# Splitting the first expert of a routed mixture: one part while the last group is routed, constant row addresses, and output per 128 tokens in the last slot

**Profile.** One profiled execution on the slowest core, in us unless ns is written; L12 is line 12 of the kernel. 1 busy time (PEld: TensorE's weight loads), 2 busy tenths in 40 slices (PEclk: granted clock), 3 DMA queues, 4 the chain that ended last, 5 costly groups with the idle time before them and its releaser, 6 DMA issues.

```text
span 855.8 us, 18021 instructions
## 1 busy us (share of the span) xinstructions
PE 821.6 (96%) x7303; PEld 777.5 (91%) x7303; DVE 433.7 (51%) x1073; ACT 280.6 (33%) x560; POOL 379.7 (44%) x387
## 2 busy tenths in 40 slices
PE   6899999999999999999999999977999999999994
PEld 6799999999999999999999999976899999999993
DVE  6577565455464465455455351566846446446000
ACT  2344232233232232222232233513354354353341
POOL 4577356155255344445436423253262362362352
PEclk8899999999999999999999999997999999999998
DMA  9854122112213113202202200236545345343001
GB/s 278 271 180 121 39 77 86 40 62 82 59 48 97 58 47 97 58 34 89 81 29 80 86 20 10 74 106 218 158 138 176 115 131 182 109 130 113 24 23 37
DMA packets 78580, 82.64 MB, mean 97 GB/s; under 512 B 5698, under 2 KB 75783, under 8 KB 78496
## 3 DMA queue, kind: packets, MB, share of 16 engines
q1 hardware_dynamic: 67136, 62.09, 24.1%
q0 software_dynamic: 4064, 11.23, 3.5%
q10 hardware_dynamic: 7296, 8.15, 3.4%
HBM read 70.22 MB, written 12.01 MB: 96 GB/s over the span
## 4 chain that ended last, share of the span: by engine, by line
PE 86%; DVE 4%; issue 4%; DMA 2%; POOL 2%; ACT 1%; ACTq 1%; POOLq 0%; DVEq 0%
PE ps L1420 35%; PE ps L1441 17%; PE ps L1535 12%; PE ps L1518 12%; PE ps L1342 2%; DVE weights L1126 2%; PE ps L1365 2%; PE ps L1504 1%; PE ps L1373 1%; PE ps L1349 1%; PE ps L1544 1%; DMA k_in<-in_k 1%; DVE weights L1124 1%; PE ps L1379 1%; DMA weights_room<-routed 1%
## 5 line engine op out<-in xcount | busy, mean ns | idle before, releaser
L1420 PE MATMUL ps<-x_groups,weights 128*128 128x384 f32 x1728 | 316.3, 338 | 1.3 <-DVE x_groups L1023 0.8
L1420 PEld LDWEIGHTS ps<-x_groups,weights 128*128 128x128 f32 x1728 | 297.4, 188 | 3.6 <-issue 1.7
L637 POOL TENSOR_TENSOR hT<-gate,hT 128x384 fp32r<-128x384 f32 x96 | 104.6, 1092 | 129.2 <-ACT hT L768 124.9
L1441 PE MATMUL ps<-weights,hT 128*128 128x392 f32 x864 | 160.6, 344 | 0.0
L1441 PEld LDWEIGHTS ps<-weights,hT 128*128 128x128 f32 x864 | 152.6, 188 | 0.4
L716 POOL TENSOR_TENSOR hT<-first_room,hT 128x448 fp32r<-128x448 f32 x64 | 79.6, 1246 | 135.4 <-ACT hT L862 135.1
L1535 PE MATMUL ps<-hT,weights 128*128 128x448 f32 x576 | 123.6, 370 | 0.0
L1518 PE MATMUL ps<-x_groups,weights 128*128 128x448 f32 x576 | 122.9, 371 | 0.0
L1141 DVE TENSOR_TENSOR gate<-ps,gate 128x384 f32<-128x384 f32 x96 | 53.5, 557 | 130.2 <-PE ps L1420 123.8
L1518 PEld LDWEIGHTS ps<-x_groups,weights 128*128 128x128 f32 x576 | 107.7, 189 | 10.0 <-ACT x_groups L853 0.5
L1535 PEld LDWEIGHTS ps<-hT,weights 128*128 128x128 f32 x576 | 106.6, 188 | 9.1
(11 more groups left out here) (200 smaller groups left out, 930.9 us busy)
## 6 DMA issues: line engine op xcount, KB each, us to landing
staged<-in_moe_w SPq DMA_DIRECT2D x32, 384.0 KB, 3.8
weights_room<-routed ACTq DMA_DIRECT2D x32, 192.5 KB
h_f<-in_moe_w SPq DMA_DIRECT2D x16, 384.0 KB, 3.9
A_room<-in_moe_w SPq DMA_DIRECT2D x16, 384.0 KB, 3.6
rk_raw<-in_rt SPq DMA_DIRECT2D x21, 256.0 KB, 3.6
rk_raw<-in_kt SPq DMA_DIRECT2D x21, 256.0 KB, 3.9
v_in<-in_v SPq DMA_DIRECT2D x22, 192.0 KB, 2.4
r_in<-in_r SPq DMA_DIRECT2D x21, 192.0 KB, 2.4
```

Of the source, the lines that this page charges most:

```text
L637: g.tensor_tensor(hT_lo[:, f, :], gate[:, f % 2, :], hT_hi[:, f, :].bitcast(F32), ALU.subtract).then_inc(hlo_ready, 1)
L1420: ins = te.matmul(ps[:, bank[f % 2], 0:GT], wt[:, c, fs], x[:, half, c, :], start=(c == 0 and m == 0), stop=(c == KC - 1 and m == 2))
L1441: ins = te.matmul(ps[:, BX2[i], 0:XW], h[:, f, ts], wt[:, f, :], start=(f == 0 and m == 0), stop=(f == FC - 1 and m == 2))
```

**Timings so far.**

| | before |
|---|---|
| time, median of 3 runs | 857.22 us (854.69 to 857.33) |
| profiled execution, time and span | 857.62 us, 855.8 us |
| PE busy | 821.6 us (96%) |
| DVE, ACT, POOL busy | 433.7, 280.6, 379.7 us |
| POOL busy tenths, slices 1 to 8 of 40 | 4577 3561 |
| DMA busy tenths, slices 1 to 8 of 40 | 9854 1221 |

**Reference program.**

```python
def _moe2_ref(x, expert_emb, tau, w1, w2):
    ...
    logits = xn @ en.T / tau
    expert_idx = np.argmax(logits, axis=1)
    ...
    for e in range(E):
        mask = expert_idx == e
        ...
        h = np.maximum(x[mask] @ w1[e], 0.0)
        out[mask] = gate_w[mask, None] * (h @ w2[e])
```

**Change tried.**

1. The slots become nine: expert 0 has one of 256 rows and one of 192, the others one of 448 each. The first 256 rows of expert 0 are loaded when the groups before the last have been scattered, into the room of `r_in` and `k_in`; the first hidden product runs where the identity products stood, with the last tile's ranking inside it, and slot 1 follows once the last group is scattered.
2. Instead of the pads, the first 512 rows of all regions are written with blank rows by four GpSimd DMAs in group 0. The row addresses are constants, and the plan on VectorE moves to the end; it serves only the loop of further slots. Where expert 0 has fewer than 256 rows before the last group, that loop runs an additional slot for expert 0.
3. The last slot's output is made with the hidden activations as the stationary operand, so that tokens lie on the partitions: four groups of products of 384 columns, with no turning back, each copied and stored by itself.

```diff
-    SLOTS = (N + E * (CH - 1)) // CH
-    TAB = SLOTS
+    NA = 2 * P
+    MORE = N // (CH + 1) + 1
+    TAB = E + MORE
+    SLOTS = [(0, 0, NA), (0, NA, CH - NA)] + [(k, 0, CH) for k in range(1, E)]
+    LAST = len(SLOTS) - 1
+    BLANK = -(-CH // P) * P
+    BLANK_AT = 4
...
+        def load_static(eng, s):
+            k, at, _ = SLOTS[s]
+            for t in range(tiles(s)):
+                row0 = k * REG + at + t * P
+                eng.dma_start(x_tiles(s)[:, t, :], routed[row0:row0 + P, :]).then_inc(rows_in, 16)
...
+            for q in range(2):
+                sp.wait_ge(scattered[q], 16 * (1 + (early + 1 - q) // 2))
+            load_static(sp, 0)
             load_slot(0)
-            sp.wait_ge(plan, 1)
-            for j in range(1, E):
+            load_slot(1, range(RING))
+            for q in range(2):
+                sp.wait_ge(scattered[q], 16 * (NT // 2 + 1))
+            load_static(sp, 1)
+            load_slot(1, range(RING, EPC))
+            for j in range(2, E):
                 load_slot(j)
...
+            def blank_rows():
+                regions = routed[0:E * REG, :].rearrange("(e r) n -> r e n", e=E)
+                for t in range(BLANK // P):
+                    pool.dma_start(regions[t * P:(t + 1) * P], row[:, 0, :].unsqueeze(1).to_broadcast([P, E, ROW])
+                                   ).then_inc(blank, 16)
...
-                    last_scatter(G, half)
+                    hidden_lo(0, lambda f: scatter(G, half, 2) if f == 1 else None)
...
-            def last_scatter(G, half):
-                pool.wait_ge(consts, 21)
-                pool.wait_ge(pads_ready, 1)
-                pool.sem_inc(begun, 1)
-                pad(0, first_pad)
-                scatter(G, half, 2)
-                for e in range(1, E):
-                    pad(e, pads_out)
...
+            def output_last():
+                base, n = buffer_of(LAST), width(LAST)
+                wait_w2(LAST)
+                for t in range(tiles(LAST)):
+                    ts = slice(t * P, min(t * P + P, n))
+                    if t >= 2:
+                        pe.wait_ge(last_copied, t - 1)
+                    for f in range(EC):
+                        if t == 0:
+                            pe.wait_ge(ehlo_ready, nth(LAST, EC, f + 1))
+                        for m, (h, o) in enumerate(((eh_hi, E_2H), (eh_hi, E_2L), (eh_lo, E_2H))):
+                            at = base + o + f * DM
+                            ins = te.matmul(ps[0:ts.stop - ts.start, BO[t % 2], 0:DM], h[:, f, ts], weights[:, at:at + DM],
+                                            start=(f == 0 and m == 0), stop=(f == EC - 1 and m == 2))
+                    ins.then_inc(last_psum, 1)
...
                 project(G, 0)
                 if ahead:
                     attention(*att_of(b, half, FC - 1))
+                else:
+                    turn_first()
                 project(G, 1)
                 rank(G, 0, ahead)
                 project(G, 2, lambda: rank(G, 1, ahead))
                 if ahead:
                     hidden_step(G + 1, 1 - half, 0)
-                rank(G, 2, ahead)
+                    rank(G, 2, ahead)
+                else:
+                    hidden(0, lambda f: rank(G, 2, ahead) if f == 2 else None)
...
-            for n in range(40):
-                keep_clock(n % 4, 1)
...
+            for t in range(tiles(LAST)):
+                n = min(P, width(LAST) - t * P)
+                act.wait_ge(last_psum, t + 1)
+                s_.copy(o_rows[0:n, t, :], ps[0:n, BO[t % 2], 0:DM]).then_inc(last_copied, 1)
...
+            pool.wait_ge(toks_kept, LAST + 1)
+            for t in range(tiles(LAST)):
+                pool.wait_ge(last_copied, t + 1)
+                pool.sem_inc(begun, 1)
+                store_tile(LAST, t)
```

More of the change, by code:

```diff
@@ L178, in fused_kernel @@
         at, small = 0, {}
-        for name, n in (("nums", TAB), ("chunk_at", CHUNKS), ("tile_at", CT), ("chunks_e", E),
-                        ("reg0", E), ("alt", E), ("count", E + 1), ("count_step", E), ("first", 2 * CT),
-                        ("end_e", 2 * E)):
+        for name, n in (("nums", MORE), ("chunk_at", CHUNKS), ("tile_at", CT), ("chunks_e", E),
+                        ("reg0", E), ("count", E + 1), ("count_step", E),
+                        ("redo", 1), ("end_e", 2 * E)):
             small[name] = small_room[:, at:at + n]
@@ L212, in fused_kernel @@
         BH, BO, BI, BT = (0, 1, 2, 3), (4, 7, 4), 5, 6
-        BI0 = (BI, BT, BO[0])
-        pad_rows = k_in[:, :]
+        BI0 = (((BI, 0), (BI, NA), (BT, 0)), ((BI, 0), (BI, NA), (BO[1], 0)))
+        pad_rows = row[:, 0, :]
         left = weights_room[:, 2 * EW:O_OL + FC * XW]
@@ L288, in fused_kernel @@
         pad_step, pads_ready = sem("pad_step"), sem("pads_ready")
-        first_pad = sem("first_pad")
+        blank, pad_row = sem("blank"), sem("pad_row")
         pads_out = sem("pads_out")
@@ L412, in run_more @@
         def run_more(eng, slot):
-            last = eng.value_load(last_i[0:1, 0:1], min_val=E - 1, max_val=SLOTS - 1)
-            with eng.Fori(E, SLOTS) as j:
+            eng.wait_ge(plan, 1)
+            last = eng.value_load(last_i[0:1, 0:1], min_val=E - 1, max_val=E + MORE - 1)
+            with eng.Fori(E, E + MORE) as j:
                 with eng.If(j <= last):
@@ L418, in run_more, with tiles, width, nth @@
             return last
+        def tiles(s):
+            return -(-SLOTS[s][2] // P) if isinstance(s, int) else CT
+        def width(s):
+            return SLOTS[s][2] if isinstance(s, int) else CH
+        def nth(s, per, plus):
+            return s * per + plus if isinstance(s, int) else s * per + (per + plus)
+        def transfers(s):
+            return 16 * sum(tiles(i) for i in range(s)) if isinstance(s, int) else s * 64
+        def load_static(eng, s):
[3 more added lines that the diff above has]
+                eng.dma_start(x_tiles(s)[:, t, :], routed[row0:row0 + P, :]).then_inc(rows_in, 16)
+        def x_place(s, c):
+            return BI0[s][c] if isinstance(s, int) and s < 2 else (BI, 0)
+        def x_tiles(s):
+            return rk_in if isinstance(s, int) and s == 0 else x_rows
+        def buffer_of(s):
+            return SLOTS[s][0] % 2 * EW if isinstance(s, int) else 0
         def piece(kind, j):
@@ L509, in _, with load_slot @@
                 fetch_v(sp, *divmod(T, TPB))
[L511 to L515, removed]
-                else:
[L517 to L520, removed]
+            def load_slot(j, pieces=range(EPC)):
+                if isinstance(j, int):
+                    expert = slice(j, j + 1)
+                else:
+                    expert = bass.ds(sp.value_load(slot_of[0:1, bass.ds(j, 1)], min_val=0, max_val=E - 1), 1)
+                for i in pieces:
+                    if not (isinstance(j, int) and j == 0):
                         sp.wait_ge(piece_done, j * EPC + (SPLIT + i - RING + 1))
@@ L621, in step @@
                             make_lo(kind, j)
+                    if G == 0 and f == BLANK_AT:
+                        blank_rows()
                 if not ahead:
@@ L625, in step @@
                 norms(G, 1)
+                if G == 0:
+                    pool.wait_ge(blank, 16 * BLANK // P)
+                if not ahead:
+                    pool.wait_ge(rows_in, transfers(1))
                 scatter(G, half, 0)
@@ new lines, in hidden_lo, with store_tile @@
+            def hidden_lo(s, between=lambda f: None):
+                n = width(s)
+                for f in range(EC):
+                    pool.wait_ge(ehhi_ready, nth(s, EC, f + 1))
+                    g.tensor_tensor(eh_lo[:, f, 0:n], eh_f[:, f % 2, 0:n], eh_hi[:, f, 0:n].bitcast(F32),
+                                    ALU.subtract).then_inc(ehlo_ready, 1)
+                    between(f)
+            def store_tile(s, t):
+                n = min(P, width(s) - t * P)
+                g.indirect_dma_start(out[:, :], bass.IndirectOffsetOnAxis(tokens_of(s)[0:n, t:t + 1], 0),
+                                     o_rows[0:n, t, :], None, bounds_check=last_token, oob_is_err=False).then_inc(stored, 16)
@@ L673, in last_scatter, with store @@
+            def store(s):
+                pool.wait_ge(toks_kept, nth(s, 1, 1))
+                pool.wait_ge(o_copied, s * KC + KC)
                 pool.sem_inc(begun, 1)
-                pad(0, first_pad)
-                scatter(G, half, 2)
-                for e in range(1, E):
-                    pad(e, pads_out)
+                for t in range(tiles(s)):
+                    store_tile(s, t)
             token_keys(0)
@@ L729, in _ @@
[L729 to L736, removed]
-            def slot(j):
+            keep_tokens(0)
+            keep_tokens(1)
+            for s in range(1, LAST + 1):
+                hidden_lo(s)
+                if s < LAST:
+                    keep_tokens(s + 1)
+                store(s - 1)
+                if s == 2:
```

(198 more changed lines are left out.)

304 lines of the change are left out of this document (106 added, 198 removed).

**Forecast.** TensorE was taken to bound the kernel nearly everywhere; 857 us less 21 at the handover, less 5 at the end, plus 6 for blank rows gave 837 us, range 827 to 852 (faster 0.83, within 0.3% 0.05, slower 0.12).

**Effect.** Change in run time: -1.1%.

The changed kernel takes 845.96 us (845.18 to 847.07, 4 runs) beside 857.28 us (854.69 to 857.74) for the kernel before: ratio 0.9885, interval 0.986 to 0.991. It is faster, by about half of what was forecast. The profiled executions have spans of 855.8 and 843.2 us, 12.6 us apart.

A forecast was written before the change was run, and what follows sets the result against it.

The forecast's parts named there:

- the main mechanism: TensorE bounds the kernel nearly everywhere, so the change gains only where TensorE has no useful work, first at the handover.
- the price of narrow products: Expert 0's products: estimated at 114 ns for 256 columns and 85 for 192, 28.7 us for 144 in two parts.
- The step on the handover: Between last projection and experts: expert 0's first 256 rows fill TensorE's gap, expert 0 ends at about 598.4, 21 us gained.
- the 5 us that were allowed for waits: In expert 0: 5 us for narrow slots running short of VectorE, GpSimd or the second load.
- The step on the end: Last output products to span's end: 28.2 us become about 23 with output by 128 tokens, 5 us gained.
- The step on the blank rows: Four GpSimd writes of 1024 rows, between 3 and 43 us on GpSimd, taken as 6 us lost on TensorE.
- the strongest of its ways to a longer time: GpSimd pays for each blank row: 43 us, about 15 absorbed, costs 28, ends at 859; slower overall had 0.12.
- The lesser rivals: Two lesser ways to a slower kernel: narrow products slower than the line, and an additional slot; no separate chances given.
- The additional slot: In the experts: an extra slot of 32 us should expert 0 be short of rows; no separate chance given.

**Where the prediction held and where it failed.**

The forecast was 837 us, 20 less than before; measured were 845.96, 11 less (ratio 0.9885, 0.986 to 0.991). The direction and the main mechanism held; the size was wrong, by a factor of about two, through two mis-sized terms above all: the end of the program and the price of narrow products. By the traces, with spans 12.6 us apart, the forecast of 20 lost 4.5 us at the end, 3.2 in the handover to the experts, 1.2 on the blank rows and 0.9 between the first and the last projection, and won 2.4, which it had not reckoned with, in the slots between.

**Main cause of the gain: TensorE works on the first expert while the last rows are scattered and loaded.** Before, TensorE had no useful work for 21.6 us between the last projection and the first expert. In the changed kernel expert 0's first 256 rows follow the projection at once. With this overlap alone undone, everything else as in the change, the kernel took as long as before (854.62 us beside 854.21 on the same chip, ratio 0.9999, 0.9984 to 1.0015), and its span was 9.7 us longer than the changed kernel's (852.9 and 843.2). The forecast put the whole gap down to the overlap; that run shows that the other parts of the change shorten the gap too, from 21.6 to 11.7 us, and that the overlap hides the rest. Of the 17.8 us in the handover 11.1 need the overlap. The other 6.7 come with the loads of the first expert's rows: two with constant addresses, issued within 0.4 us ahead of the weights and landed in 2.4, instead of four issued over 4.2 us, of which the last took 7.5 beside the loads of weights. Which of these differences counts was not run one by one.

**The step on the handover: 21 us forecast, 17.8 measured.** The mis-sized term is the narrow product. From 203 ns at 448 columns and 173 at 384 the forecast drew a line to 114 ns at 256 and 85 at 192. Measured were about 122 and 113: the line flattens, and expert 0's 144 products in two parts cost 33.8 us instead of 28.7. It was luck that the 5 us that were allowed for waits covered nearly all of that; the waits themselves came on top, 2.3 us in the first part's output alone, because the last scatter stands in GpSimd's queue between two steps that make the low parts of the hidden activations. The trace of the kernel before had a hint: its transposes, another kind of product on 128x128 weights, have 128 columns, and four of them take 0.44 us in the chain of waits, 110 ns each, where the line would give about 55.

```profile
613.25 0.44 PE ps L1544 x4
```

The Trainium skill (TensorE: Matmul & The Clock Gate, sections "Back-to-back issue gap" and "LDWEIGHTS (loading the stationary operand)") says that the spacing of products is set by weight load and product together, and gives a load of 128 columns as 128/1.2, 107 ns. This case's spacing agrees with such a floor, 113 ns at 192 columns and 110 in the transposes; no run here tested the load itself.

**The step on the end: 5 us forecast, 0.5 measured.** The products were sized about right (96 in 17.8 us with a wait of 0.65, forecast 16.6). What failed was the step from the last store to the end of the span, which the forecast took over as a fixed 5 us; measured were 7.8. The 5 us were GpSimd's closing drain: it lasted 3.4 to 5.6 us in the traces and ended 4.6 to 4.7 us behind the last work in GpSimd's queue, store or loop. That loop goes over further slots, none of which is needed here. Before, it ran while the last four stores were being issued together and ended 0.2 us behind the last one; with each store waiting for its own copy, the loop comes after the last one and takes until 2.9 us after its engine part (835.45 to 838.3). Without the loop on GpSimd the kernel took 841.08 us (ratio 0.9856; the changed kernel has 0.9885), and from the first output product to the end 24.9 us instead of 27.7. With the old form of the output put back it took 844.87 us (ratio 0.9894), within the uncertainty of the changed kernel: by the times the new form of the output brought nothing.

**The step on the blank rows: 6 us forecast, 7.2 measured, by another mechanism.** The size came near by luck, for what costs the time was not what the forecast reckoned with; in three other runs with the same writes in the same place it was 4.4 to 5.8 us. The forecast, and the strongest of its ways to a longer time, let GpSimd pay by rows, up to 43 us. Four writes of 1024 rows held GpSimd for 3.6 us in all, 0.89 each, not much more than one of 64 rows (0.68). The cost was on the DMA engines: the 6.3 MB, with the loads of the time, kept them full (busy share 1.03) from 60 to 82 us, one small load issued in that time took 17.0 us to land instead of 2.2, and TensorE waited 5.6 us for it and then ran 18 products at a lower clock, 5.17 us instead of 3.40. With half the blank bytes the kernel took 838.9 us (ratio 0.9805), and its first group of tokens lost nothing. The Trainium skill (DMA: Bandwidth & Descriptors, section "Queues, rings and completion order") says that each DMA engine takes turns between its queues by whole packets; by that rule a small load would share the engines rather than stand behind all the bytes. The trace agrees from 72 to 84 us, where the queue of the blank rows moved 724 packets and that of the loads 753; but with 3.08 MB and 1.07 the loads had only 28% of the engines' time, and 1.3 MB of earlier loads stood before this one on its own queue. Between 66 and 70 us no packet of the loads moved, though two had been issued at 65.5 and 65.9; why stays open.

**The lesser rivals.** That narrow products are slower than the line came true, as told above. The additional slot, feared in case expert 0 is short of rows, was not needed: no round of the loop did any work.

Part of the difference between the spans, 2.4 us in the slots of 448 rows, was not forecast, and no run asked for its cause.

**What to carry to other kernels.**

Work that fills an engine's gap is worth the gap less what splitting it costs: size the pieces by a measured product of that width, not by a line from wider ones. When large writes are put "early, where there is time", look at the loads that are issued while they run and at the buffer they read, for both can hand the wait to the bottleneck. Shortening the last stage helps only as far as the queue that closes the program is free: what stands behind the last store in it belongs to the critical path.

**What the runs showed of the hardware that was not expected.**

- A GpSimd write of 1024 rows of 1540 bytes held the engine 0.89 us, one of 512 rows 0.69 and one of 64 rows 0.68; over this range issuing is almost free of the number of rows.
- fp32r products on 128x128 weights: 203 ns apart at 448 columns, 173 at 384, about 122 at 256 and 113 at 192; transposes of 128 columns are 110 apart.
- While the blank rows were written, the software and the hardware DMA queue moved 724 and 753 packets in 12 us, of 4.3 and 1.4 KB: equal turns gave the larger packets 74% of the engines' time and the loads 28%.
- GpSimd's closing drain ended 4.6 us (without the loop) behind the engine part of the last store, and with the loop it took 4.65 us from the loop's end, although every store had landed 1.6 us before it began. In the kernel before it took 3.4 us and ended 4.6 us behind the loop. What sets this time was not looked for.
